# Attention in front of two mixture layers: one joint shift-and-scale instruction on VectorE, reciprocals once a head, and another order of TensorE's work in two of six tiles

**Trace summary.** One profiled execution on the slowest core, in us unless ns is written; L12 is line 12 of the kernel. 1 busy time (PEld: TensorE's weight loads), 2 busy tenths in 40 slices (PEclk: granted clock), 3 DMA queues, 4 the chain that ended last, 5 costly groups with the idle time before them and its releaser, 6 DMA issues.

```text
span 778.1 us, 13696 instructions
## 1 busy us (share of the span) xinstructions
PE 749.8 (96%) x4312; PEld 670.6 (86%) x4312; DVE 530.9 (68%) x1091; ACT 443.0 (57%) x884; POOL 170.3 (22%) x223
## 2 busy tenths in 40 slices
PE   7999999999999898999999998999999999999995
PEld 5899999999999887899999996888888888888884
DVE  6999989999999887888888885433454334643322
ACT  4787888778788664677777774324343233432310
POOL 8384434544546316100000000000010000010001
PEclk9999999999999996999999999999999999999999
DMA  4252222323221405756666664322333323342001
GB/s 127 73 187 80 70 74 76 81 68 88 71 76 43 137 11 167 249 193 210 215 206 210 213 209 146 97 96 82 115 115 125 106 82 106 115 132 81 1 1 54
DMA packets 66198, 89.27 MB, mean 115 GB/s; under 512 B 6816, under 2 KB 48736, under 8 KB 66144
## 3 DMA queue, kind: packets, MB, share of 16 engines
q1 hardware_dynamic: 62688, 79.15, 33.4%
q0 software_dynamic: 3456, 9.44, 3.6%
HBM read 74.52 MB, written 6.29 MB: 104 GB/s over the span
## 4 chain that ended last, share of the span: by engine, by line
PE 90%; DVE 6%; issue 1%; DMA 1%; ACT 1%; POOL 0%; POOLq 0%; ACTq 0%; DVEq 0%
PE PTP L1561 25%; PE SP L1561 12%; PE OT L1416 8%; PE SP L1384 8%; PE PTP L1573 7%; PE SP L1580 7%; PE PTP L1435 6%; PE PTP L1574 3%; PE SP L1581 3%; PE PRB L1338 3%; PE OT L1401 3%; PE PRB L1313 2%; DVE FR L919 2%; DVE AR L1025 1%; DVE FR L992 1%
## 5 line engine op out<-in xcount | busy, mean ns | idle before, releaser
L932 DVE TENSOR_TENSOR FR<-AR,FR 128x1024 fp32r<-128x1024 f32 (+3 forms) x191 | 180.9, 959 | 154.3 <-ACT FR L753 124.2
L1561 PE MATMUL PTP<-FR 128*128 128x512 f32 x864 | 203.1, 391 | 3.0 <-DVE FR L932 3.0
L1561 PEld LDWEIGHTS PTP<-FR 128*128 128x128 f32 x864 | 163.2, 189 | 37.3 <-issue 3.3
L753 ACT ACTIVATE FR<-AR 128x1024 fp32r<-128x1024 f32 x114 | 118.4, 1053 | 0.2 <-DMA AR<-in_moe_w_a_dram 0.2
L648 POOL DMA_INDIRECT out_dram<-AR x12 | 11.7, 975 | 447.0 <-DVE AR L1280 445.2
L1561 PE MATMUL SP<-FR 128*128 128x512 f32 x432 | 103.6, 389 | 0.0
L684 ACT ACTIVATE FR<-PTP 128x384 fp32r<-128x384 f32 x188 | 82.7, 496 | 31.7 <-PE PTP L1435 31.4
L670 ACT ACTIVATE AR<-SP,AR 128x768 f32<-128x768 f32 x95 | 95.0, 1000 | 7.2 <-DVE AR L982 5.4
L992 DVE TENSOR_TENSOR FR<-PTP,FR 128x384 fp32r<-128x384 f32 x186 | 94.6, 550 | 2.9 <-ACT FR L684 2.3
L1561 PEld LDWEIGHTS SP<-FR 128*128 128x128 f32 x432 | 81.1, 188 | 16.8
L1025 DVE TENSOR_REDUCE AR<-SP 128x1 f32<-128x768 f32 x96 | 91.3, 951 | 5.5 <-PE SP L1384 3.9
(11 more groups left out here) (150 smaller groups left out, 951.2 us busy)
## 6 DMA issues: line engine op xcount, KB each, us to landing
AR<-in_moe_w_dram SPq DMA_DIRECT2D x64, 512.0 KB, 4.3
AR<-in_moe_w_a_dram SPq DMA_DIRECT2D x18, 512.0 KB, 3.4
AR<-in_moe_w_b_dram SPq DMA_DIRECT2D x18, 512.0 KB, 3.4
AR<-in_moe_w_out_dram SPq DMA_DIRECT2D x18, 512.0 KB, 4.3
FR<-FR SPq DMA_DIRECT2D x32, 192.0 KB, 2.7
AR<-in_q_dram SPq DMA_DIRECT2D x16, 192.0 KB, 2.5
AR<-in_k_dram SPq DMA_DIRECT2D x16, 192.0 KB, 2.4
AR<-in_v_dram SPq DMA_DIRECT2D x16, 192.0 KB, 2.4
```

The source lines that it names most:

```text
L753: act.activation(ring(c)[0], RAW[c % NRAW], ACT.Copy).then_inc(chunk_hi, 1)
L932: return dve.tensor_tensor(out, a, b, op)
L1561: ins = pe.matmul(ps, l, r, start=first and m == 0, stop=last and m == 2)
```

**Timings so far.**

- median of 3 runs: 780.58 us (780.31 to 782.07)
- profiled execution, its time: 779.76 us
- its span: 778.1 us
- PE busy: 749.8 us (96%)
- DVE busy: 530.9 us (68%)
- ACT busy: 443.0 us (57%)
- PE busy in 160 to 280 us (attention): 116.58 of 120 us, granted clock 0.99
- DVE busy in 160 to 280 us: 109.71 of 120 us
- the chain, one head (200.34 to 217.18 us): 16.84 us

**Computes.**

```python
q_bucket = sum((q @ proj > 0) * powers)        # 6 bits; the same for k
mask = q_bucket[:, None] == k_bucket[None, :]
scores = where(mask, q @ k.T / sqrt(64), -1e9)
scores = scores - max(scores, axis=-1)
attn = exp(scores)
out = (attn / (sum(attn, axis=-1) + 1e-9)) @ v
```

**Modification.** VectorE: the scale and the bias of a tile come from one instruction that writes two columns, `(nmx < MISS/2) * [1, nmx]`, in place of two instructions that write one each; the column of ones is set once at the start. The denominators and their reciprocals are made once a head for six tiles, in tile 2 behind `low_parts`, in place of twice a head for three tiles (ahead of `shift` in tile 2, ahead of `scaled_group` in tile 5). TensorE: in tile 0 `values` goes ahead of `score` and `turn`, in tile 1 `next_head` goes ahead of `turn`.

```diff
-        nmx = AR[:, (o := take(12)):o + 12]
-        scl = AR[:, (o := take(12)):o + 12]
-        nbs = AR[:, (o := take(12)):o + 12]
+        NM, SB = (carve(AR, take(24), [12, 2]) for _ in range(2))
...
+            dve.memset(NM.rearrange("p t c -> p (t c)"), 1.0).then_inc(spare_zero, 1)
...
                         dve.wait_ge(maxed, tau)
-                        dve.tensor_scalar(scl[:, c:c + 1], nmx[:, c:c + 1], MISS / 2, None, ALU.is_lt)
-                        dve.tensor_scalar(nbs[:, c:c + 1], nmx[:, c:c + 1], MISS / 2, nmx[:, c:c + 1], ALU.is_lt, ALU.mult).then_inc(shifts, 1)
+                        dve.scalar_tensor_tensor(out=SB[:, c, :], in0=NM[:, c, 1:2].to_broadcast([P, 2]), scalar=MISS / 2, in1=NM[:, c, :],
+                                                 op0=ALU.is_lt, op1=ALU.mult).then_inc(shifts, 1)
...
-                    c = (1 - u) * NQ + g * GT
-                    dve.tensor_scalar(rden[:, g * GT:(g + 1) * GT], rsum[:, c:c + GT], 1e-9, None, ALU.add).then_inc(recs, 1)
-                    dve.wait_ge(recs, 2 * n + 1)
-                    dve.reciprocal(rrec[:, g * GT:(g + 1) * GT], rden[:, g * GT:(g + 1) * GT]).then_inc(recs, 1)
+                    c = (1 - u) * NQ
+                    dve.wait_ge(probs, NQ * h)
+                    dve.tensor_scalar(rden, rsum[:, c:c + NQ], 1e-9, None, ALU.add).then_inc(recs, 1)
+                    dve.wait_ge(recs, 2 * h - 1)
+                    dve.reciprocal(rrec, rden).then_inc(recs, 1)
...
                 if t == 2:
-                    reciprocals()
                     shift()
                     low_parts()
+                    reciprocals()
                     scaled_group()
                     maximum()
...
                 if t == 5:
                     shift()
                     low_parts()
-                    reciprocals()
                     scaled_group()
                     maximum()
...
                 if t == 0:
                     next_head()
+                    values()
                     score()
                     turn()
-                    values()
                 if t == 1:
                     score()
                     values()
+                    next_head()
                     turn()
-                    next_head()
```

More of the change, by code:

```diff
@@ L669, in exponential @@
                         need(act, probs_t, 2 * tau - 4)
-                        act.activation(PR[te % 2].rearrange("p (b k) -> p b k", b=2), SP[te % 2][:, :, 0:HALF], ACT.Exp, bias=nbs[:, c:c + 1],
-                                       scale=scl[:, c:c + 1], accum_out=rsum[:, c:c + 1]).then_inc(probs, 1)
+                        act.activation(PR[te % 2].rearrange("p (b k) -> p b k", b=2), SP[te % 2][:, :, 0:HALF], ACT.Exp, bias=SB[:, c, 1:2],
+                                       scale=SB[:, c, 0:1], accum_out=rsum[:, c:c + 1]).then_inc(probs, 1)
                 def high_parts():
@@ L733, in _ @@
                 c = (tile // NQ % 2) * NQ + tile % NQ
-                act.activation(PR[tile % 2].rearrange("p (b k) -> p b k", b=2), SP[tile % 2][:, :, 0:HALF], ACT.Exp, bias=nbs[:, c:c + 1],
-                               scale=scl[:, c:c + 1], accum_out=rsum[:, c:c + 1]).then_inc(probs, 1)
+                act.activation(PR[tile % 2].rearrange("p (b k) -> p b k", b=2), SP[tile % 2][:, :, 0:HALF], ACT.Exp, bias=SB[:, c, 1:2],
+                               scale=SB[:, c, 0:1], accum_out=rsum[:, c:c + 1]).then_inc(probs, 1)
             for n in range(2):
@@ L1010, in scaled_group @@
                         return
-                    dve.wait_ge(recs, 2 * n + 2)
+                    dve.wait_ge(recs, 2 * h)
                     dve.wait_ge(fin, n + 1)
@@ L1024, in maximum @@
                         dve.wait_ge(scores, tau + 1)
-                        dve.tensor_reduce(out=nmx[:, c:c + 1], in_=SP[t % 2][:, :, 0:HALF], axis=AX.XY, op=ALU.max, negate=True).then_inc(maxed, 1)
+                        dve.tensor_reduce(out=NM[:, c, 1:2], in_=SP[t % 2][:, :, 0:HALF], axis=AX.XY, op=ALU.max, negate=True).then_inc(maxed, 1)
                 def next_bits():
@@ L1056, in step @@
                     low_parts()
-                    reciprocals()
                     scaled_group()
                     maximum()
+            dve.wait_ge(spare_zero, 2)
             dve.wait_ge(bit_rows, 11)
@@ L1092, in _ @@
                                       PTH[1][:, 3 * b:3 * b + 3, cols].bitcast(f32), ALU.subtract).then_inc(end_lo, 1)
-            n = 4 * (NH - 1)
+            n = 2 * (NH - 1)
             dve.wait_ge(probs, TAU_END)
```

**Predicted.** The prediction took TensorE to bound attention. From 780.6 us it took 0.8 us (0.5 for quicker recovery after the low-part stall, 0.3 from tile 5), giving 779.8 us, range 777.0 to 782.3.

**Outcome.** The kernel now needs 1.2% more time.

The changed kernel takes 789.61 us (median of 5 runs, 789.16 to 791.4), the kernel before 781.12 us over 5 runs: ratio 1.0115, 95% interval 1.0101 to 1.0129. The profiled execution took 789.16 us, its span is 787.5 us against 778.1 us. The time lies above the predicted range, and the forecast had the other direction. A ratio and its interval come from all runs of both kernels; it is not the quotient of the two medians and differs from it by up to 0.15%.

The account below looks back on a forecast made before the run.

Parts of the forecast that it names:

- TensorE bounds attention, and most of VectorE's work is not waited for: Attention: TensorE works 116.58 of 120 us; its pieces nearly fill the 16.84 us head chain; little VectorE saving lies on it.
- The joint instruction costs about 0.20 us and saves 0.4 us of VectorE a head: VectorE shift and scale: one instruction of about 0.20 us replaces a 0.27 us pair, six times a head, saving 0.4 us.
- The only irregular stall is one of 2.3 us for a low part, and a lighter VectorE recovers from it sooner: TensorE once waited 2.3 us for a low part; a lighter VectorE catches up sooner afterwards, estimated gain 0.5 us.
- The reciprocals behind the low parts delay the scaling of tile 2 by up to 0.1 us, and tile 5 gives that back: Scaling in tiles 2 and 5: up to 0.1 us a head later in tile 2, cancelled by 0 to 0.1 gained.
- 0.3 us for tile 5: Scaling of tile 5, no longer behind the reciprocals: 0.3 us gained over all heads.
- The strongest way to the other side: Late tile 2 scaling and tile 1 exponential stall 15 heads 0.2 us each: 783.5 us; slower by over 0.2%, chance 0.19.
- TensorE's new order moves pieces of unchanged length and counts 0: TensorE's reorder in tiles 0 and 1: pieces keep their length, slack seen for each, counted as 0.

**Why the prediction was wrong.**

The prediction was 779.8 us, 0.8 us faster; measured were 789.61 us against 781.12 us before.

**The main cause is the joint shift-and-scale instruction.** With this instruction as the only change the kernel took 791.19 us (ratio 1.0141), and with two instructions put back into the changed kernel it took 783.49 us instead of 789.61. So about 6 of the 8.5 us are its doing. With the two instructions put back the kernel is still 2.9 us above the kernel before of the same runs (780.62 us): that is the reciprocals' new place together with TensorE's new order. The joint instruction reads two tensor operands from SBUF. When a GpSimd `tensor_tensor` that reads SBUF is running, it is held until that one ends: its median is 0.161 us, but 17 of 95 instances last 0.38 to 2.18 us, and 16 of the 17 end within 0.02 us of a GpSimd `tensor_tensor`. With one of the two operands moved to PSUM, in the same place and of the same kind, no instance passed 0.222 us and the kernel took 783.57 us. The Trainium skill, "SBUF — State Buffer", section "Who interferes with whom", says that a VectorE instruction with two SBUF inputs contends with a GpSimd instruction that reads SBUF. The Trainium skill, "SBUF — State Buffer", section "SBUF: two separate sides", says that the one that starts first keeps the shared ports for its whole instruction and the other is blocked. The traces agree with both, with 2.18 us beside a GpSimd instruction of 2.34 us that began 0.17 us earlier. The two single-operand instructions before, one column each, never passed 0.156 and 0.207 us.

Point by point:

- *TensorE bounds attention, and most of VectorE's work is not waited for.* True on average, but the chain maximum, shift, exponential, transposition, low part runs through the shift, and VectorE was busy 109.71 of 120 us. The changed kernel still works off its hold of about 0.75 us a head: over ten heads it is only 0.23 us slower than with two instructions put back. With the joint instruction as the only change it does not, and a head takes 0.38 us longer. A hold of 2 us beside a GpSimd instruction of 2.3 us is worked off in neither.
- *The joint instruction costs about 0.20 us and saves 0.4 us of VectorE a head.* This step failed. It took the duration from the instructions replaced, and took it as fixed whatever runs beside it. Undisturbed, the instruction is even cheaper than that, 0.161 us. But the sum of the 95 instances is 28.4 us, of which about 15 us is the median's worth (95 x 0.161); the rest is holding.
- *The only irregular stall is one of 2.3 us for a low part, and a lighter VectorE recovers from it sooner.* Wrong way round. That stall looks like a hold too: in the kernel before, a VectorE group of 128x12 int32 at 261.95 us lasted 2.37 us and ended 0.1 us behind a GpSimd instruction of 1.91 us that began at 262.30. The group has one tensor operand and began 0.35 us ahead of GpSimd's instruction, and no run took it apart, so this is not shown. In the changed kernel the joint instruction follows that group and meets GpSimd's next one, so TensorE stands for 3.52 us there, and two stalls are new: 1.32 us at 256.9 us, and, at 47.6 us, 0.94 us. Up to the regular heads and behind them the changed kernel loses 2.6 and 3.35 us.
- *The reciprocals behind the low parts delay the scaling of tile 2 by up to 0.1 us, and tile 5 gives that back.* The mechanism was right and mis-sized. Alone, the delay is 0.07 us and the head grows from 16.87 to 17.01 us, 782.28 us in all (ratio 1.0016). With the new order it is 0.26 us and the head takes 17.16 us: 783.49 us (ratio 1.0045). Tile 5 gives nothing back: without the reciprocals in front of it, its scaling starts 1.08 us after the closing matmuls began, against 1.04 before. The prediction let the two cancel and then still counted 0.3 us for tile 5 in its sum. The strongest way to the other side, 3 us from the late scaling of tile 2, was real and came to about this size, but it is the smaller part of the loss.
- *TensorE's new order moves pieces of unchanged length and counts 0.* Right for it alone: 780.11 us, ratio 0.9996. It is not free beside the reciprocals: with them the scaling of tile 2 is 0.26 us late and not 0.07.

The parts do not add up: joint instruction alone 1.41%, reciprocals alone 0.16%, order alone nothing, all three 1.15%. A reading that fits, though no run isolates it, is that they share one slack, in front of the scaling. With the joint instruction the reciprocals ahead of tile 5's scaling are in the way (1.36 us behind the start of the closing matmuls); without them there that is 1.08 us, but tile 2 then waits, 1.25 us. With the reciprocals put back where they were and the rest of the change kept, the kernel took 792.05 us, no gain. Why a scaling behind a reciprocal starts 0.22 us after it in tile 2, and 0.08 us after it in tile 5 before, was not taken apart.

**What to carry to other kernels.**

Two instructions with one tensor operand and one column each can be cheaper than one with two operands in SBUF: before fusing, look at what GpSimd does at that moment, and keep one operand in PSUM if it works on SBUF; that was 6 us here. The kernel before already gave the warning, in an instruction of 159 ns that once took 919. A row of medians hides this; look at the longest instance of a line and at whether its end falls on another engine's end. And when an engine is 90% full, several small shifts of its work use the same slack: their costs were neither fixed nor additive here.

**What the runs showed of the hardware that was not expected.**

- A small size did not shorten the hold: an instruction over 128x2 elements stood for 2.18 us. Two operands in SBUF are not the only way to be held: `TENSOR_SCALAR` over 128x3, with one tensor operand, in SBUF, lasted 0.63, 0.92 and 0.82 us in three of its 30 instances before the change, each time ending within 0.03 us of a GpSimd instruction (the longest at 58.01 us, GpSimd's at 57.99), while the same over 128x1 never passed 0.156 us in 95 instances. Why the one and not the other was not tried.

```profile
L1003 DVE TENSOR_SCALAR AR<-AR x30: 157/159/919, 29.4 to 278.8; 128x3 f32<-128x3 f32 x30
L981 DVE TENSOR_SCALAR AR<-AR x95: 122/153/156, 13.5 to 277.7; 128x1 f32<-128x1 f32 x95
```

- The low parts, which read one operand from PSUM and one from SBUF, ran beside the same GpSimd instructions at their usual 1.01 to 1.02 us for two.
- With a scaling only 0.07 us late in one tile and 0.03 us in another, TensorE's pieces kept their lengths, and still the head became 0.14 us longer: the matmuls behind each scaling started that much later, and nothing in the rest of the head made it up.
